# A three-layer fp32 kernel on one core: block sums, splits, output weights and pair sums put at other places in the queues

## The diff under test

- **Block 0's sums a tile earlier.** POOL does `xs_sums_part(0)` in step 16 and `w_lo_part(0)`, `w_sums_part(1)` in step 17. DVE does all of block 0's `xs_lo` in step 18, three ahead of `find_stats(17)`. ACT's two later `w_hi` of chunk 1 move from step 17 to behind `keep_p16(0)`.
- **Block 2's splits in order of use.** DVE's `xs_lo` of block 2 leave period 3: A11 goes between `gate_a(4)` and `val_b(4)`, five behind `val_b(4)`, S4 between `gate_a(5)` and `val_b(5)`; `st_a(4)` comes behind `st_b(4)`. ACT keeps its order and spreads the copies over other places.
- **Output weights.** T3 and B11 go to the memory of weight chunk buffer 0 and are issued after the p3 of period 29; B22 and B21 follow after that of period 31. Each load has its own semaphore and POOL waits for each where it uses it. Lots 0 and 1 take places in block 0's memory.
- **Last pair sums.** `pair_sums(33)` waits for operation 1 of the output layer and `pair_sums(35)` for operation 5; their stores move into SP's loop behind the lot loads of g = 1 and g = 5.

```diff
@@ -52,9 +52,10 @@
 W_B12, W_B11, W_B21, W_B22, W_T1, W_T3, W_T2, W_N4 = range(8)
+X2_HI = (X_A11, X_A22, X_A12, X_S1, X_S3, X_S2, X_S4)
 X_ORDER = ((X_A11, X_S3, X_S2, X_A22, X_A12, X_S1, X_S4),
            (X_A11, X_A22, X_A12, X_S3, X_S2, X_S1, X_S4),
-           (X_A11, X_A22, X_A12, X_S1, X_S3, X_S2, X_S4))
+           (X_A11, X_S3, X_S2, X_A22, X_A12, X_S1, X_S4))
 PAIRS = [n for n, (c, _) in enumerate(ORDER) if c % 2]
@@ -151,11 +152,12 @@
-        wo_raw = at("wo_raw", X_AT[0] + 3072, [P, 7, CHUNKS2, 256])
-        wo_lo = at("wo_lo", X_AT[0] + 3072, [P, 7, CHUNKS2, 256], F32R)
+        WO_AT = [W_AT0, W_AT0 + 6144] + [X_AT[0] + 15360 + 6144 * i for i in range(5)]
+        wo_raw = [at(f"wo_raw{slot}", o, [P, CHUNKS2, 256]) for slot, o in enumerate(WO_AT)]
+        wo_lo = [at(f"wo_lo{slot}", o, [P, CHUNKS2, 256], F32R) for slot, o in enumerate(WO_AT)]
         wo_hi = [at(f"wo_hi{o}", X_AT[1] + 3072 + 6144 * o if o < 3 else X_AT[2] + 3072 + 6144 * (o - 3),
                     [P, CHUNKS2, 256], F32R) for o in range(7)]
-        LOT_AT = ([W_AT0, W_AT0 + 6144] + [X_AT[1] + 21504 + 6144 * i for i in range(4)]
+        LOT_AT = ([X_AT[0] + 3072 + 6144 * i for i in range(2)] + [X_AT[1] + 21504 + 6144 * i for i in range(4)]
                   + [W_AT0 + 12288 + 6144 * i for i in range(3)] + [X_AT[2] + 27648 + 6144 * i for i in range(6)])
@@ -389,19 +391,15 @@
-            def load_wo():
-
-                sp.wait_ge(p3_ready, LAST - 3)
-                for k in range(2):
-                    for slot in range(2 * k, 2 * k + 2):
-                        sp.dma_start(wo_raw[:, slot, :, :].rearrange("p c n -> p (c n)"),
-                                     wo_d[slot]).then_inc(wo_in[k], 16)
+            def load_wo(slots):
+
+                sp.wait_ge(p3_ready, LAST_OF[C2 - 3] + 1 if slots[0] < O_B21 else LAST - 3)
+                for slot in slots:
+                    sp.dma_start(wo_raw[slot].rearrange("p c n -> p (c n)"), wo_d[slot]).then_inc(wo_in[slot], 16)
...
                 g = k // LOTS
-                if k == 0:
-                    sp.wait_ge(p3_ready, LAST_OF[C2 - 3] + 1)
                 if k == 2:
@@ -417,8 +415,10 @@
             for n in range(LAST - 3):
+                if n == LAST_OF[C2 - 3]:
+                    load_wo((O_T3, O_B11))
                 if n == LAST - 4:
-                    load_wo()
+                    load_wo((O_B22, O_B21))
                 if n in PAIRS:
@@ -426,8 +426,6 @@
                 load_lot(k)
-            store_pair(LAST - 2)
-            store_pair(LAST)
@@ -451,6 +449,10 @@
                         load_lot(LOTS * (g + RING // LOTS) + k)
+                if g == 1:
+                    store_pair(LAST - 2)
+                if g == 5:
+                    store_pair(LAST)
                 if g % 7 >= 4:
@@ -863,15 +865,17 @@
                     keep_p16(0)
+                    for lot in (1, 2):
+                        w_hi_part(1, lot)
                 if is_at(t, TILES + 1):
...
                 early = is_early(t)
-                if is_at(t, TILES - 2) or is_at(t, TILES - 1):
+                if is_at(t, TILES - 2):
                     for lot in (1, 2):
-                        w_hi_part(t - TILES + 2, lot)
+                        w_hi_part(0, lot)
                 if isinstance(t, int) and t > 0:
@@ -934,10 +938,10 @@
                 if n == 3:
-                    for slot in X_ORDER[2][2 * place:2 * place + 2][:2 if place < 2 else 1]:
+                    for slot in ((X_A11, X_A22), (X_A12,), (X_S1,))[place]:
                         xs_hi_part(2, slot)
-                if n == 4 and place < 2:
-                    xs_hi_part(2, X_ORDER[2][5 + place])
+                if n == 4:
+                    xs_hi_part(2, (X_S3, X_S2, X_S4)[place])
                 for c in range(W_BUFS, C2):
@@ -958,10 +962,11 @@
                     act_e.wait_ge(p3_ready, LAST + 1)
-                act_e.wait_ge(wo_in[slot // 2 if slot < O_T1 else 1], 32)
-                if slot in (O_T3, O_T1, O_T2, O_N4):
+                if slot in (O_B11, O_B21, O_B22):
+                    act_e.wait_ge(wo_in[slot], 16)
+                else:
                     act_e.wait_ge(wo_sums, WO_SUMS[slot] if slot != O_T2 else 3)
-                copy(wo_hi[o][:, :, :], wo_raw[:, slot, :, :]).then_inc(wo_hi_done, 1)
+                copy(wo_hi[o][:, :, :], wo_raw[slot][:, :, :]).then_inc(wo_hi_done, 1)
@@ -1090,7 +1095,7 @@
-                dve.wait_ge(xs_hi_done[j], X_ORDER[j].index(slot) + 1)
+                dve.wait_ge(xs_hi_done[j], (X2_HI if j == 2 else X_ORDER[j]).index(slot) + 1)
                 if slot != X_S4:
@@ -1157,6 +1162,9 @@
                 early = is_early(t)
+                if is_at(t, TILES):
+                    for slot in X_ORDER[0][:3]:
+                        xs_lo_part(0, slot)
                 if prev:
@@ -1164,7 +1172,7 @@
                 if is_at(t, TILES):
-                    for slot in X_ORDER[0][1:]:
+                    for slot in X_ORDER[0][3:]:
                         xs_lo_part(0, slot)
@@ -1178,8 +1186,6 @@
                     invert_sums(t + 1, 1)
-                if is_at(t, TILES - 1):
-                    xs_lo_part(0, X_ORDER[0][0])
                 if cur:
@@ -1237,27 +1243,26 @@
                     w2_lo_part()
-                if n == 4:
-                    for slot in X_ORDER[2][2:4]:
-                        xs_lo_part(2, slot)
-                st_a(n - 1)
+                if n != 5:
+                    st_a(n - 1)
                 gate_b(n)
                 gate_a(n)
-                if n == 3:
-                    for slot in X_ORDER[2][:2]:
-                        xs_lo_part(2, slot)
                 if n == 4:
-                    xs_lo_part(2, X_ORDER[2][4])
+                    xs_lo_part(2, X_ORDER[2][0])
+                if n == 5:
+                    xs_lo_part(2, X_ORDER[2][6])
                 if n == LAST:
...
                 val_b(n)
+                if n == 4:
+                    for slot in X_ORDER[2][1:6]:
+                        xs_lo_part(2, slot)
                 if n == LAST:
...
                 if n == 4:
-                    for slot in X_ORDER[2][5:]:
-                        xs_lo_part(2, slot)
+                    st_a(n)
                 if n == LAST - 1:
@@ -1331,10 +1336,10 @@
                 if is_at(t, TILES - 2):
+                    xs_sums_part(0)
+                if is_at(t, TILES - 1):
                     w_lo_part(0)
                     w_sums_part(1)
-                if is_at(t, TILES - 1):
-                    xs_sums_part(0)
                 if is_at(t, TILES):
@@ -1402,12 +1407,17 @@
-                pool.wait_ge(wo_in[0], 32)
-                pool.wait_ge(wo_in[1], 32)
-                w = [wo_raw[:, slot, :, :].rearrange("p c n -> p (c n)") for slot in range(7)]
-                sums(((w[O_T1], w[O_T3], ALU.subtract, w[O_B11]), (w[O_T3], w[O_B22], ALU.subtract, w[O_T3]),
-                      (w[O_T2], w[O_B22], ALU.subtract, w[O_T1]), (w[O_N4], w[O_B21], ALU.subtract, w[O_T2])),
-                     wo_sums, 0)
+                pool.wait_ge(p3_ready, LAST - 3)
+                pool.wait_ge(wo_in[O_T3], 16)
+                pool.wait_ge(wo_in[O_B11], 16)
+                w = [wo_raw[slot].rearrange("p c n -> p (c n)") for slot in range(7)]
+                sums(((w[O_T1], w[O_T3], ALU.subtract, w[O_B11]),), wo_sums, 0)
+                pool.wait_ge(wo_in[O_B22], 16)
+                pool.wait_ge(wo_sums, 1)
+                sums(((w[O_T3], w[O_B22], ALU.subtract, w[O_T3]), (w[O_T2], w[O_B22], ALU.subtract, w[O_T1])), wo_sums, 1)
+                pool.wait_ge(wo_in[O_B21], 16)
+                pool.wait_ge(wo_sums, 3)
+                sums(((w[O_N4], w[O_B21], ALU.subtract, w[O_T2]),), wo_sums, 3)
@@ -1433,6 +1443,10 @@
                         w_lo_part(c)
+                if n == LAST - 2:
+                    pool.wait_ge(*op_ready(1))
+                if n == LAST:
+                    pool.wait_ge(*op_ready(5))
                 if n in PAIRS:
```

6 lines of the change are left out of this document (3 added, 3 removed).

## What the kernel has to compute

```python
def reference(**kwargs):
    attn_out = _attn_ref(**attn_kwargs)          # (4, 8, 576, 64), window 128, biased softmax
    x = attn_out.transpose(0, 2, 1, 3).reshape(2304, 512)
    h = x @ moe_w_in                             # (2304, 1024)
    solu = h * softmax(h)
    ln = (solu - mean) / sqrt(var + 1e-6) * g_ln
    x = ln @ moe_w_out                           # (2304, 512)
    g = x @ w_gate                               # (2304, 1536)
    val = x @ w_val
    return (g * sigmoid(g) * val) @ w_out        # (2304, 512)
```

## Where the time went without the edit

| what | value |
|---|---|
| median of 3 runs (lowest, highest) | 806.08 us (805.06, 806.68) |
| profiled execution: its own time | 807.44 us |
| profiled execution: span | 804.6 us |
| mean granted TensorE clock | 0.992 |
| busy: PE | 756.2 us, 94% |
| busy: PE weight loads | 710.3 us, 88% |
| busy: DVE | 536.6 us, 67% |
| busy: ACT | 434.6 us, 54% |
| busy: POOL | 392.7 us, 49% |
| DMA | 111.35 MB, mean 138 GB/s |
| chain that ended last | PE 66%, DVE 13%, issue 7%, ACT 7%, POOL 4%, DMA 2% |

### Its profile

The page is one execution under the profiler, slowest core; times in us unless marked ns, Lnnn a source line. Parts: engine busy times, 40 slices in busy tenths (PEclk is TensorE's granted clock), DMA queues, the critical chain, the costliest instruction groups (busy, mean ns, idle before and its releaser), DMA issues.

```text
span 804.6 us, 12888 instructions
## 1 busy us (share of the span) xinstructions
PE 756.2 (94%) x4512; PEld 710.3 (88%) x4512; DVE 536.6 (67%) x945; ACT 434.6 (54%) x872; POOL 392.7 (49%) x408
## 2 busy tenths in 40 slices
PE   5788999999999999996998999999999988999998
PEld 4667888888888888886997999999999987999998
DVE  4777887777777777766557555555555569954441
ACT  6897666666666666654553443434433356735250
POOL 4575344444444444466574687785949489000000
PEclk9999999999999999998999999999999999999999
DMA  8542343333333333122151324142333575885732
GB/s 295 208 143 105 107 158 104 105 106 108 106 111 104 104 104 104 42 77 85 35 187 69 107 98 146 67 156 93 138 121 138 209 262 187 320 275 199 246 127 78
DMA packets 48284, 111.35 MB, mean 138 GB/s; under 512 B 3952, under 2 KB 29296, under 8 KB 48240
## 3 DMA queue, kind: packets, MB, share of 16 engines
q1 hardware_dynamic: 48240, 110.78, 40.1%
HBM read 76.55 MB, written 34.21 MB: 138 GB/s over the span
## 4 chain that ended last, share of the span: by engine, by line
PE 66%; DVE 13%; issue 7%; ACT 7%; POOL 4%; DMA 2%; SPq 0%; ACTq 0%; DVEq 0%; POOLq 0%
PE banks L560 27%; PE banks L708 15%; PE banks L546 10%; PE banks L522 6%; ACT fold L740 3%; DVE negmax L1018 2%; POOL x_raw L1358 2%; PE banks L505 2%; PE banks L509 2%; DVE fold L1008 2%; DVE negmax L1015 2%; PE banks L532 1%; DMA wo_raw<-in_wo 1%; DVE lnt_lo L1081 1%; DVE lot_lo L1119 1%
## 5 line engine op out<-in xcount | busy, mean ns | idle before, releaser
L560 PE MATMUL banks<-xs_hi,w_hi 128*128 128x384 f32 x504 | 169.5, 336 | 7.9 <-DVE v_sum L1134 4.2
L560 PE MATMUL banks<-xs_lo,w_hi 128*128 128x384 f32 x504 | 168.9, 335 | 0.0
L560 PE MATMUL banks<-xs_hi,w_lo 128*128 128x384 f32 x504 | 168.9, 335 | 0.0
L560 PEld LDWEIGHTS banks<-xs_hi,w_hi 128*128 128x128 f32 x504 | 95.1, 189 | 9.6 <-DVE v_sum L1134 4.9
L1287 POOL TENSOR_TENSOR k_lo<-qk_raw,kq 64x512 fp32r<-64x512 f32 x35 | 44.9, 1283 | 111.3 <-ACT kq L721 111.3
L560 PEld LDWEIGHTS banks<-xs_lo,w_hi 128*128 128x128 f32 x504 | 95.0, 189 | 0.0
L560 PEld LDWEIGHTS banks<-xs_hi,w_lo 128*128 128x128 f32 x504 | 95.0, 189 | 0.0
L546 PE MATMUL banks<-lnt_hi,wout_hi 128*128 (+1 forms) x288 | 88.6, 308 | 0.6 <-ACT x_out L721 0.6
L708 PE MATMUL banks<-lot_hi,wo_hi 128*128 128x384 f32 x252 | 84.8, 336 | 1.6 <-DVE lot_lo L1119 1.4
L708 PE MATMUL banks<-lot_hi,wo_lo 128*128 128x384 f32 x252 | 84.2, 334 | 0.0
L708 PE MATMUL banks<-lot_lo,wo_hi 128*128 128x384 f32 x252 | 84.2, 334 | 0.0
(11 more groups left out here) (100 smaller groups left out, 1886.8 us busy)
## 6 DMA issues: line engine op xcount, KB each, us to landing
qk_raw<-in_qk SPq DMA_DIRECT2D x36, 768.0 KB, 4.3
lot_raw<-unit_scratch SPq DMA_DIRECT2D x63, 384.0 KB, 4.5
unit_scratch<-st_sums SPq DMA_DIRECT2D x18, 576.0 KB, 4.2
unit_scratch<-st_even SPq DMA_DIRECT2D x18, 384.0 KB, 2.5
unit_scratch<-st_odd SPq DMA_DIRECT2D x18, 384.0 KB, 3.2
w_raw<-in_wb SPq DMA_DIRECT2D x12, 512.0 KB, 4.3
v<-in_v SPq DMA_DIRECT2D x18, 256.0 KB, 2.7
x_scratch<-x_out SPq DMA_DIRECT2D x18, 256.0 KB, 2.2
```

The lines of the kernel that those rows point to most:

```text
L560: last = mm(ps[n % 2], w_of[l][:, k * P:(k + 1) * P], x_of[r][:, k * HALF:(k + 1) * HALF], start=start and k == 0 and i == 0, stop=k == 1 ...
```

## On the chip

New time over old: 0.9831, so faster.

| | before | after |
|---|---|---|
| median (lowest, highest), us | 806.17 (805.06, 806.68), 4 runs | 792.63 (791.47, 792.84), 4 runs |
| ratio, 95% interval | | 0.9831 [0.9814, 0.9848] |
| profiled execution: its own time, span | 807.44, 804.6 | 792.84, 790.9 |
| mean granted TensorE clock | 0.992 | 0.998 |
| busy: PE, DVE, ACT, POOL, us | 756.2, 536.6, 434.6, 392.7 | 752.1, 532.9, 433.8, 392.0 |

The change makes the kernel 13.5 us faster where 17.3 were forecast. The measured time lies 3.8 us above the predicted one: inside the outer range of 785.3 to 794, but outside the 786.5 to 790.5 that was given the chance of 0.71.

What follows compares the result with a forecast made beforehand. PE, busy 94% of the span, was taken as the bound, with 20.7 us lost to waits and low clock at three spots. 6.6 + 3.6 + 7.1 = 17.3 us off 806.08 gave 788.8; range 786.5 to 790.5 (0.71), outer 785.3 to 794.

Steps and rivals of the forecast that it cites:

- Part 1: Last token tile: block 0's sums earlier end PE's wait and low clock, 7.2 less 0.6 for late keep_p16: 6.6 us.
- Part 2: Block 2's splits in steps 3 to 5: 4.4 us won less 0.8 for two short new waits: 3.6 us.
- Part 3: Change to the output stage: earlier output weights win 8.9 less a new 1.8 us wait: 7.1 us.
- Part 4: Output stage: last pair sums moved behind operations 1 and 5; cost 0, their gain counted inside the 7.1 us.
- Cost 0: Output stage: operation 7's lots ready at 703 at the latest, before PE reaches it, so moving the pair sums costs nothing.
- sums 5.4 to 7: POOL's moved pair sums in the output stage: 5.4 to 7 us, up to 1.73 an op.
- PE reaches operation 7 at ... 707.2: Deadline taken for operation 7's lots in the output stage: 663.5 + 7 x 6.24 = 707.2.
- DVE stays the bound in spot C: Rival: POOL's sums run to 660 or pair sums hold five splits; gain 13 to 15, 791 to 793; chance 0.15.
- spot C: Change to the output stage, 656.19 to 685.90: 20.8 us of PE work in 29.7, a loss of 8.9.
- Layer 2's start: Rival: late statistics hold keep_p16 2 us or more, or the clock falls; 790.6 to 792; chance 0.1.
- The rival on the slower side: Block 1's lots late behind SP's store_pair(33); slower only if 17 us later still, at 724; time 808; chance 0.02.
- The clause on port contention: Output stage: a split beside POOL takes 0.82 us more; by the skill's rule it could lose a whole POOL op.

Runs made afterwards that it cites:

- the last kernel: Changed kernel with its four remaining PE waits mended by queue order alone (keep_p16(0), A11's and S3's splits, two val_b moved ahead): 787.30 us, ratio 0.9744.
- the memset: Changed kernel with a DVE memset of 32 columns of an unused bank behind each wo_lo of the output loop: 789.96 us, ratio 0.9786.
- e2: Changed kernel with the pair sums of step 33 released by operation 0 instead of 1, 6.2 us earlier: 792.13 us, ratio 0.9826.

## Afterwards

### Why the prediction was right, and where it was wrong

**Part 1: right, 6.07 against 6.6.** The gap of DVE and the low clock went as said. The statistics moved behind three xs_lo, and this is the term that was too small: 4.4 us later against PE, where 2.5 to 3.5 were forecast, since DVE's hmax came forward by only 5.7 us (370.12 to 364.44) and PE's products by 7.1. Normalise stood 1.69 us for the shift, a little over the 1.5 allowed, and keep_p16 cost 0.86 where I took 0.6. The rest of the miss is inside the execution's own differences: the part without that wait gave 7.06 where 7.2 were forecast.

**Part 2: right, 3.35 against 3.6.** The two waits that are left stand where they were forecast, at the first two products of step 5, with 0.52 and 0.36 for 0.5 and 0.3. The profile puts the first to "issue"; that it was A11's split is argued from its place, and the last kernel, which moves this split, has no such wait.

**Part 3: right, 6.87 against 7.1.** POOL's weight sums start at 628.54 without the wait of the earlier trace rows. They take 19.15 us, 1.20 each, where I took 1.15. The terms given for DVE's queue add up to 662.5 at the least, not to 662.3; successive instructions overlap by some 0.08 us, and the val_b ended at 652.91, which is 662.26 by before's time. One wait of 1.49 us on v_sum at step 35 came where 1.8 was forecast, and none on lot_lo.

**Part 4: the step that failed.** It says "Cost 0", and it cost 2.57 us. Two terms of it were wrong, and both were needed. The first is a size: "sums 5.4 to 7" took 13.0 (666.84 to 679.82), since the first of them was kept out for 8.51. From there on the chain was quicker than its bounds: from the end of the sums to the first lots' issue 5.2 us (679.82 to 685.05) where up to 11.1 were allowed for landing, and 8.6 to the end of operation 7's splits (693.61) where 9 were. So the whole chain took 26.8 us, and the bounds, 7 + 11.1 + 9, held it. The slow sum ate what the stores left over. The second is the deadline: "PE reaches operation 7 at ... 707.2". The lots are wanted at operation 7, but their splits stand in DVE's queue ahead of operation 5's val_b, which PE wants at operation 6, one operation of 6.24 us earlier than the deadline used: by the prediction's own numbers at 701, where it had the lots ready "at 703 at the latest". So its bounds already held a wait of 2 us, which it didn't see. The experiments take the two apart. With the order changed and the sums as slow as ever there is no wait; with the memset or an early start, the sums quick and the order left, there is none either. So the deadline is the step that was wrong by its own reasoning; the slow sum is what turned it into a wait. The prediction asked of every other wait "what is queued behind the waiting instruction", and not of this one.

Of the 3.8 us between forecast and measured time, 2.57 are this wait; 0.25 each come from parts 2 and 3, 0.5 from part 1. That is 3.6; the other 0.25 is that the two profiled executions lie 13.7 us apart and the medians 13.45 (806.08 - 792.63).

**The rivals.** The number fell into the 791 to 793 of the rival that DVE stays the bound in spot C, but its mechanism was not what happened: DVE's splits held the first pair sum. The sums behind it did make three splits 2.27 us longer (4.96 against 2.69), and PE didn't wait for these. Layer 2's start took 0.86 us back, not 2. The rival on the slower side, block 1's lots too late because SyncE stands in store_pair, had the right place; its price was set by the wrong deadline. With part 3 left out, the same mechanism took 7 us and the clock with it.

**The clause on port contention.** I had priced a split beside POOL at 0.82 us more, DVE's cost. e2's splits show exactly that, 2.47 for three. What I did not consider was that POOL could be the one that loses. The Trainium skill (SBUF — State Buffer, "Who interferes with whom") calls the shared ports an exclusive lock, in which one engine holds them for its whole instruction and the other blocks; it says also that issue order decides who blocks. The traces agree that one or the other engine pays, but the block of POOL lasted 8.5 to 12.5 us, across up to eleven DVE instructions, not one.
